# Where the first two weight slabs are split: in pairs 4 to 7 of the attention stage, or in the flush behind the last pair

## The chip, the cores and the metric

The kernel runs on one core of one Trainium2 chip. The metric is the device time of one execution in microseconds (us); for the kernel before it is the median of three runs. A profiled execution, taken apart from these, gives the rows below.

## What is computed

Attention over 32 heads of 576 tokens, then a feed-forward block with layer normalisation, then a gated block with a causal convolution of five taps. All of it is float32.

```python
attn = softmax(rotate(q) @ rotate(k).T / sqrt(64)) @ v        # B=4, H=8, S=576, D=64
x = attn.transpose(0, 2, 1, 3).reshape(4, 576, 512)
xn = (x - mean(x)) / sqrt(var(x) + 1e-6) * g_ln
x = x + maximum(xn @ w_ch1, 0) @ w_ch2                        # 512 -> 2048 -> 512
gate = sigmoid(sum_k conv_w[k] * x shifted by 4 - k tokens)
out = (gate * (x @ w_val)) @ w_out
```

## The kernel before

**Pairs.** The attention stage goes over 16 pairs of heads (`PAIRS`). For each pair TensorE (PE) makes scores, turns the probabilities and multiplies by the values; VectorE (DVE) takes row maxima and copies halves of what was turned; ScalarE (ACT) takes exponentials and copies the rest; GpSimd (POOL) prepares the next pairs' rotated q and k (five operations a pair); SyncE (SP) issues the transfers. The order on each engine is written out by hand in `PE_ORDER`, `ACT_ORDER` and `DVE_ORDER`; steps named "last ..." belong to the pair before. There is a seventeenth round, `pair == PAIRS`, in which only the "last ..." steps are left: the flush. In it PE also turns the first four token tiles of the feed-forward stage ("next turn"), and ACT and DVE write them out as a rounded part and a remainder, `normed_hi` and `normed_lo` ("next evict"). Between pairs all four engines meet at semaphores: DVE's maximum needs PE's scores, ACT's exponential needs the maximum, PE's next scores need the exponential.

**Chunks.** After the flush the other stages run over five chunks of columns (`CHS`: four of 512 tokens, one of 256). In a chunk `up f` (f from 0 to 15) multiplies by 128 columns of `w_ch1` into `ps_h`, ACT and DVE make `h_hi` and `h_lo` of it (`relu`), and `down f` multiplies those by `w_ch2` into the four banks `ps_y`. PE's order is up 0, two residual tiles, up 1, two residual tiles, down 0, up 2, down 1, up 3, down 2, and so on. `down f` waits for `h_lo` of f.

**Slabs.** Each product is made of three matmuls (weight hi by data hi, weight hi by data lo, weight lo by data hi), so each weight has to be split once into hi and lo. A slab is 128 x 1024 float32 (512 KB) of a weight: a DMA lands it, ACT writes hi (for `w_ch1` two activations of 128 x 512, scaled by `g_ln`; for the others one copy of 128 x 1024), and DVE writes lo in the same shapes. The slabs of `w_ch1` are ("up", n), those of `w_ch2` ("down", n). Columns for up 0 to up 3 need ("up", 0) and ("up", 1); those for up 4 to up 7 need ("up", 2) and ("up", 3).

In the kernel before, ("up", 0) and ("up", 1) are the `first_slabs`. SP issues their loads in rounds 2 and 4; ACT splits them in pairs 4 and 6 (one slab, two activations, each time) and DVE one half each in pairs 4, 5, 6 and 7. The other 18 are the late slabs, `FIRST_LATE`, which take turns in three places of the tile `spare` (`late_places[n % 3]`). Slab n may be loaded when slab n - 3 has been split (`late_lo` at n - 2); slabs 0 and 1 are issued behind pair 13's other transfers, slab 2 in the flush, the others in SP's order behind it, with the stores of the last pair's tokens (`store`) and the loads of two token tiles of chunk 1 (`load`) between them. In chunk 0 ACT and DVE take a slab or two behind each `relu`, by `SLABS_AFTER`. All waits and issues of SP are in one queue.

**Names.** L1191 is DVE's reciprocal, once a pair. L1033 and L1207 are the splits on ACT and DVE inside the pairs; L1108 and L1305 those of an "up" slab among the late ones, L1105 and L1302 those of a "down" slab. L1039 and L1231 are "next evict". L1022 is ACT's copy of the attention output `o_t`, which PE's last transposes (L838, L840) need. L898 to L900 are the three matmuls of a product, L908 the residual. L1064 and L1257 are `relu` on ACT and DVE. L524 and L527 store tokens, L550 loads token tiles, L543 lands a late slab.

Of the kernel before, what the change touches and what calls it, by code (L numbers as in the profile page):

```python
# [27 lines left out]
UNITS = 2 * NQ  # L28
# [49 lines left out]
def steps_of(order, pair):  # L78
# [18 lines left out]
UP_SLABS = KT // UP_STEP  # L97
FIRST_SLABS = UP_SLABS
FIRST_LATE = [("down", 0), ("up", 2), ("down", 1), ("up", 3), ("up", 4), ("down", 2), ("up", 5), ("down", 3), ("up", 6),
              ("down", 4), ("up", 7), ("down", 5), ("down", 6), ("down", 7), ("out", 0), ("out", 1), ("value", 0), ("value", 1)]  # L100
SLABS = len(FIRST_LATE)
NATIVE = 2
SLAB_PAIRS = (4, 6)
HALVES = 2
WARM = (3, 3)
# [10 lines left out]
def act_steps(pair):  # L116
    steps = steps_of(ACT_ORDER, pair)
    if pair in SLAB_PAIRS:
        steps = after(steps, ("turn", LOW, 0), ("slab", SLAB_PAIRS.index(pair), 0))
    if pair == PAIRS:  # L120
        steps = after(steps, ("last out", 0, 0), *[("next evict", 0, t) for t in range(NTS[0])])
    return steps


def dve_steps(pair):
    steps = steps_of(DVE_ORDER, pair)

    if pair in SLAB_PAIRS:
        steps = after(steps, ("scores", 1, 4), ("slab", SLAB_PAIRS.index(pair), 0))
    if pair - 1 in SLAB_PAIRS:  # L130
        steps = after(steps, ("scores", 1, 4), ("slab", SLAB_PAIRS.index(pair - 1), 1))
    if pair == PAIRS - 2:
        steps = after(steps, ("turn", HIGH, 0), ("next stats", 0, 0))
        steps = after(steps, ("turn", HIGH, 1), ("next stats", 0, 1))
    if pair == PAIRS - 1:
        steps = after(steps, ("turn", HIGH, 0), ("next scale", 0, 0), ("next scale", 0, 1))
        steps = after(steps, ("turn", HIGH, 1), ("next stats", 0, 2), ("next stats", 0, 3))
        steps = after(steps, ("scores", 1, 4), ("next scale", 0, 2), ("next scale", 0, 3))
    if pair == PAIRS:
        steps = after(steps, ("last turn", TAILS, 4), *[("next evict", 0, t) for t in range(NTS[0])])  # L140
    return steps
# [29 lines left out]
OUT_SLABS = FIRST_LATE.index(("value", 0))  # L171
SLABS_AFTER = ((1, 2), (3,), (4, 5), (6,), (7,), (8,), (9,), (10,), (11,), (12,), (13,), (14,), (15,), (16,), (17,))
FIRST_CHUNK = [("slab", 0)]
for kind, n in CHUNK:
# [27 lines left out]
def program(nc, qk, v, cos, sin, ident, g_ln, w_ch1, w_ch2, w_val, conv_w, w_out, out):  # L202
# [3 lines left out]
    with ExitStack() as ctx:  # L206
# [93 lines left out]

        first_slabs = [up_slab(n) for n in range(FIRST_SLABS)]
        first_places = [spare[:, 2 * S:2 * S + SLAB], x_tok[:, :, :].rearrange("p a n -> p (a n)")]
        whole = {"down": slabs(w_ch2, w2, SLAB // DM), "out": slabs(w_out, wx, SLAB // DM), "value": slabs(w_val, wx, SLAB // DM)}
# [16 lines left out]
        v_loaded = [sem(f"v_loaded{n}") for n in range(2)]  # L320
        slab_landed = [sem(f"slab_landed{n}") for n in range(3)]
        slab_hi = sem("slab_hi")
        slab_lo = sem("slab_lo")
        cleared = sem("cleared")
# [153 lines left out]
        def _(sp):  # L478
# [50 lines left out]

            def land_first(n):  # L530
                weight, hi, _, _ = first_slabs[n]

                sp.wait_ge(scores_ready, 2 * UNITS)
                sp.dma_start(like(first_places[n], hi), weight).then_inc(slab_landed[n], 16)

            def land_late(n):
                at_least(sp, late_lo, n - 2)
                if n == 0:
                    sp.wait_ge(slab_lo, HALVES * FIRST_SLABS)
                if n == 2:  # L540
# [46 lines left out]
            for pair in range(PAIRS):  # L587
# [147 lines left out]
        def _(pe):  # L735
# [253 lines left out]
        def _(act):  # L989
# [38 lines left out]

            def first_part(n):
                _, hi, _, k = first_slabs[n]  # L1030
                act.wait_ge(slab_landed[n], 16)
                for j in range(UP_STEP):
                    act.activation(hi[:, j, :], like(first_places[n], hi)[:, j, :], ACT.Copy,  # L1033
                                   scale=g_tile[:, k + j:k + j + 1]).then_inc(slab_hi, 1)

            def evict(c, t):
                act.wait_ge(x_turned, turned_at(c, t))
                at_least(act, up_done, FT * c)
                act.copy(normed_hi[:, :, t * P:(t + 1) * P],  # L1039
                         turn_bank(c, t)[:, :].rearrange("p (k n) -> p k n", k=KT)).then_inc(normed_hi_ready, 1)  # L1040

            for pair in range(PAIRS + 1):
                for kind, x, y in act_steps(pair):
# [47 lines left out]
            def late_part(c, n):  # L1091
                if n == 0:

                    act.wait_ge(tokens_turned, 2 * PAIRS)
                if n == W2_SLABS:

                    for par in range(2):
                        act.wait_ge(stored[par], 32 * (PAIRS // 2))
                if n == OUT_SLABS:
                    act.wait_ge(wo_saved, 2 * 16)  # L1100
                act.wait_ge(late_landed[n % 3], 16 * (n // 3 + 1))
                _, hi, _, k = late_slabs[n]
                place = like(late_places[n % 3], hi)
                if k is None:
                    act.copy(hi, place).then_inc(late_hi, UP_STEP)  # L1105
                else:
                    for j in range(UP_STEP):
                        act.activation(hi[:, j, :], place[:, j, :], ACT.Copy, scale=g_tile[:, k + j:k + j + 1]).then_inc(late_hi, 1)  # L1108

# [35 lines left out]
        def _(dve):  # L1145
# [57 lines left out]

            def first_part(n, half):
                _, hi, lo, k = first_slabs[n]
                dve.wait_ge(slab_hi, HALVES * n + half + 1)
                dve.scalar_tensor_tensor(out=lo[:, half, :], in0=like(first_places[n], hi)[:, half, :],  # L1207
                                         scalar=g_tile[:, k + half:k + half + 1], in1=hi[:, half, :].bitcast(F32),
                                         op0=ALU.mult, op1=ALU.subtract).then_inc(slab_lo, 1)

            def take_stats(c, t):
# [17 lines left out]
            def evict(c, t):  # L1229
                dve.wait_ge(normed_hi_ready, turned_at(c, t))  # L1230
                dve.tensor_tensor(normed_lo[:, :, t * P:(t + 1) * P], turn_bank(c, t)[:, :].rearrange("p (k n) -> p k n", k=KT),  # L1231
                                  normed_hi[:, :, t * P:(t + 1) * P].bitcast(F32), ALU.subtract).then_inc(normed_lo_ready, 1)

            for pair in range(PAIRS + 1):
                for kind, x, y in dve_steps(pair):
# [61 lines left out]
            def late_part(c, n):  # L1297
                dve.wait_ge(late_hi, UP_STEP * (n + 1))
                _, hi, lo, k = late_slabs[n]
                place = like(late_places[n % 3], hi)  # L1300
                if k is None:
                    dve.tensor_tensor(lo, place, hi.bitcast(F32), ALU.subtract).then_inc(late_lo, 1)  # L1302
                    return
                for j in range(UP_STEP):
                    split = dve.scalar_tensor_tensor(out=lo[:, j, :], in0=place[:, j, :], scalar=g_tile[:, k + j:k + j + 1],  # L1305
                                                     in1=hi[:, j, :].bitcast(F32), op0=ALU.mult, op1=ALU.subtract)
                split.then_inc(late_lo, 1)

# [74 lines left out]
```

## Time and profile before

| | |
|---|---|
| median of 3 runs | 799.05 us (798.75 to 799.05) |
| the profiled execution | 797.57 us |
| its span, first to last instruction | 795.8 us |
| PE busy | 772.4 us, 97% |
| DVE busy | 410.6 us, 52% |
| ACT busy | 310.1 us, 39% |
| POOL busy | 219.4 us, 28% |
| mean granted TensorE clock | 0.991 |

The span is cut into three parts: the pairs up to about 262 us, the flush up to 270 us, and the chunks to the end. 1.8 us of the profiled execution lie outside its span. In the page's timeline each row begins with the start and the duration in us; a bracket at its end is the idle time of that engine ahead of it and what ended that.

### The profile page before, as it was taken

The page shows a single profiled execution, that of the slowest core. Times are in us where ns is not written, and L with a number is a line of the kernel's source. Part 1 is how long each engine was busy: PE and PEld are TensorE (multiplying, and loading weights), DVE is VectorE, ACT ScalarE, POOL GpSimd, SP SyncE. Part 2 cuts the span into 40 slices and gives each one's busy share as a digit, 9 for nine tenths or more (in the row PEclk, how much of TensorE's full clock was granted, in tenths as well). Part 3 has the DMA queues.
Part 4 walks back from the last instruction along what each step waited for, and adds up shares of the span by engine and source line. Part 5 has one row for each costly group of instructions (what it writes and reads, how often), then busy time and mean ns, then how long its engine had stood idle before and what let it go on. Part 6 is the DMA issues. An engine that isn't in the chain of part 4 may idle for free.

```text
span 795.8 us, 13746 instructions
## 1 busy us (share of the span) xinstructions
PE 772.4 (97%) x5500; PEld 603.0 (76%) x5500; DVE 410.6 (52%) x751; ACT 310.1 (39%) x676; POOL 219.4 (28%) x130
## 2 busy tenths in 40 slices
PE   8999989999999999999999999999999999999996
PEld 4566666666666688888888888888888888889995
DVE  4777788777778643443623035622046440147216
ACT  3777776777777533233202123112132111132221
POOL 4999878898961000000001000000000010000002
PEclk8999999999999999999999999999999999999998
DMA  8687765577671643264002440020610030400800
GB/s 221 141 222 188 205 174 153 147 186 194 167 202 48 164 159 105 91 226 106 1 1 106 154 110 2 1 100 32 200 39 1 0 107 27 158 1 1 337 34 27
DMA packets 70735, 90.33 MB, mean 114 GB/s; under 512 B 24080, under 2 KB 52624, under 8 KB 67856
## 3 DMA queue, kind: packets, MB, share of 16 engines
q1 hardware_dynamic: 70240, 88.86, 39.0%
q8 instruction: 44, 0.72, 0.4%
q10 hardware_dynamic: 432, 0.59, 0.2%
q14 instruction: 19, 0.16, 0.1%
HBM read 62.53 MB, written 13.63 MB: 96 GB/s over the span
## 4 chain that ended last, share of the span: by engine, by line
PE 90%; DVE 6%; ACT 2%; issue 1%; DMA 1%; POOL 0%; SPq 0%; ACTq 0%; DVEq 0%; POOLq 0%
PE ps_out L825 10%; PE ps_y L899 8%; PE ps_y L898 8%; PE ps_y L900 8%; PE ps_h L899 8%; PE ps_h L898 8%; PE ps_h L900 8%; PE ps_scores L767 6%; PE ps_ring L898 4%; PE ps_ring L899 4%; PE ps_ring L900 4%; PE ps_turn L794 3%; DVE neg_max L1173 2%; PE ps_scores L769 2%; DVE w_lo L1207 1%
## 5 line engine op out<-in xcount | busy, mean ns | idle before, releaser
L1257 DVE SCALAR_TENSOR_TENSOR h_lo<-ps_h,h_hi 128x512 fp32r<-128x512 f32 (+1 forms) x80 | 51.0, 638 | 292.1 <-ACT h_hi L1064 292.1
L1064 ACT ACTIVATE h_hi<-ps_h 128x512 fp32r<-128x512 f32 (+1 forms) x80 | 44.5, 556 | 304.6 <-PE ps_h L900 304.5
L1009 ACT ACTIVATE probs<-ps_scores,neg_max 128x576 f32<-128x576 f32 (+1 forms) x160 | 118.6, 742 | 62.6 <-DVE neg_max L1173 61.1
L1173 DVE TENSOR_REDUCE neg_max<-ps_scores 128x1 f32<-128x576 f32 (+1 forms) x160 | 119.7, 751 | 44.8 <-PE ps_scores L769 36.2
L898 PE MATMUL ps_h<-normed_hi,w_hi 128*128 128x512 f32 (+1 forms) x320 | 119.7, 374 | 0.0
L899 PE MATMUL ps_h<-normed_lo,w_hi 128*128 128x512 f32 (+1 forms) x320 | 119.2, 373 | 0.0
L900 PE MATMUL ps_h<-normed_hi,w_lo 128*128 128x512 f32 (+1 forms) x320 | 119.2, 373 | 0.0
L898 PE MATMUL ps_y<-h_hi,w_hi 128*128 128x512 f32 (+1 forms) x320 | 118.9, 371 | 0.0
L900 PE MATMUL ps_y<-h_hi,w_lo 128*128 128x512 f32 (+1 forms) x320 | 118.3, 370 | 0.0
L899 PE MATMUL ps_y<-h_lo,w_hi 128*128 128x512 f32 (+1 forms) x320 | 118.3, 370 | 0.0
L689 POOL TENSOR_TENSOR rstd<-moments,eps 128x1 f32<-128x1 f32 x18 | 4.3, 240 | 401.4 <-DVE moments L1221 400.2
L767 PE MATMUL ps_scores<-moved 64*128 64x288 f32 (+1 forms) x420 | 90.0, 320 | 3.9 <-ACT probs L1009 3.9
L769 PE MATMUL ps_scores<-parts 64*128 64x288 f32 (+1 forms) x420 | 90.0, 320 | 0.0
L767 PEld LDWEIGHTS ps_scores<-moved 64*128 64x128 f32 (+1 forms) x420 | 57.1, 175 | 34.0 <-ACT probs L1009 17.3
L825 PE MATMUL ps_out<-pt,v_main 128*64 128x288 f32 x512 | 79.5, 421 | 1.1 <-ACT o_t L1022 0.6
L900 PEld LDWEIGHTS ps_h<-normed_hi,w_lo 128*128 128x128 f32 x320 | 60.2, 188 | 11.6
L899 PEld LDWEIGHTS ps_h<-normed_lo,w_hi 128*128 128x128 f32 x320 | 60.3, 188 | 11.3
L898 PEld LDWEIGHTS ps_h<-normed_hi,w_hi 128*128 128x128 f32 x320 | 60.3, 188 | 11.1
L898 PEld LDWEIGHTS ps_y<-h_hi,w_hi 128*128 128x128 f32 x320 | 60.4, 189 | 10.5
L899 PEld LDWEIGHTS ps_y<-h_lo,w_hi 128*128 128x128 f32 x320 | 60.4, 189 | 10.5
L900 PEld LDWEIGHTS ps_y<-h_hi,w_lo 128*128 128x128 f32 x320 | 60.4, 189 | 10.3
L769 PEld LDWEIGHTS ps_scores<-parts 64*128 64x128 f32 (+1 forms) x420 | 57.1, 175 | 0.0
(147 smaller groups left out, 1356.2 us busy)
## 6 DMA issues: line engine op xcount, KB each, us to landing
moved<-parts SPq DMA_DIRECT2D x28, 432.0 KB, 5.7
raw<-in_qk SPq DMA_DIRECT2D x15, 576.0 KB, 6.9
swapped<-in_qk SPq DMA_DIRECT2D x60, 144.0 KB, 5.3
spare<-in_w_ch SPq DMA_DIRECT2D x15, 512.0 KB, 3.8
v_main<-in_v SPq DMA_DIRECT2D x32, 128.0 KB, 2.4
x_scratch<-tokens SPq DMA_DIRECT2D x16, 256.0 KB, 2.4
wx_hi<-wo_hi_scratch SPq DMA_DIRECT2D x4, 1024.0 KB, 4.7
wx_lo<-wo_lo_scratch SPq DMA_DIRECT2D x4, 1024.0 KB, 8.4
```

What stands on the lines that cost most here:

```text
L767: pe.matmul(ps_scores[h][0:rows, 0, 0:NC], moved[par][across, a, start:start + rows], moved[par][across, b, S:], start=opens, stop=closes)
L769: last_one = pe.matmul(ps_scores[h][0:rows, 1, 0:NC], parts[par][native, a, start:start + rows], parts[par][native, b, S + NC:], start=ope ...
L794: last_low = pe.transpose(ps_turn[LOW][:, (n - 1) * TAIL:n * TAIL], p[low, keys[n - 1]:keys[n - 1] + P], id_sb[low, low])
L825: last_one = pe.matmul(ps_out[h * D:(h + 1) * D, 0:NC], lhs, pt[:, block_, cols], start=(n == 0), stop=(n == FULL))
L898: pe.matmul(out_, w_hi, hi, start=opens, stop=False)
L899: pe.matmul(out_, w_hi, lo, start=False, stop=False)
L900: return pe.matmul(out_, w_lo, hi, start=False, stop=closes)
L1009: act.activation(p[0:rows, h, :].rearrange("p (c n) -> p c n", c=2), ps_scores[h][0:rows, :, 0:NC], ACT.Exp, bias=neg_max[0:rows, par, t, ...
L1064: act.activation(h_hi[:, f % 2, 0:CHS[c]], ps_h[f % 2][:, 0:CHS[c]], ACT.Relu).then_inc(h_hi_ready, 1)
L1173: dve.tensor_reduce(neg_max[0:rows, pair % 2, t, h:h + 1], ps_scores[h][0:rows, :, 0:NC], AX.XY, ALU.max, negate=True).then_inc(max_ready, 1)
L1207: dve.scalar_tensor_tensor(out=lo[:, half, :], in0=like(first_places[n], hi)[:, half, :], scalar=g_tile[:, k + half:k + half + 1], in1=hi[ ...
L1257: dve.scalar_tensor_tensor(out=h_lo[:, f % 2, 0:CHS[c]], in0=ps_h[f % 2][:, 0:CHS[c]], scalar=0.0, in1=h_hi[:, f % 2, 0:CHS[c]].bitcast(F3 ...
```

## The change

The two first slabs become numbers 0 and 1 of the late slabs, and all others move up by two. Their loads in rounds 2 and 4 and their splits in pairs 4 to 7 are gone; both are split in the flush. The number of slabs in all, 20, and the arithmetic are unchanged.

```diff
-FIRST_LATE = [("down", 0), ("up", 2), ("down", 1), ("up", 3), ("up", 4), ("down", 2), ("up", 5), ("down", 3), ("up", 6),
+FIRST_LATE = [("up", 0), ("up", 1), ("down", 0), ("up", 2), ("down", 1), ("up", 3), ("up", 4), ("down", 2), ("up", 5), ("down", 3), ("up", 6),
...
-SLAB_PAIRS = (4, 6)
-HALVES = 2
+FLUSH_SLABS = 2
...
 def act_steps(pair):
-    if pair in SLAB_PAIRS:
-        steps = after(steps, ("turn", LOW, 0), ("slab", SLAB_PAIRS.index(pair), 0))
     if pair == PAIRS:
+        steps = after(steps, ("last turn", LOW, 4), ("slab", 0, 0))
         steps = after(steps, ("last out", 0, 0), *[("next evict", 0, t) for t in range(NTS[0])])
+        steps = after(steps, ("last sums", 0, 0), ("slab", 1, 0))
...
 def dve_steps(pair):
-    if pair in SLAB_PAIRS:
-        steps = after(steps, ("scores", 1, 4), ("slab", SLAB_PAIRS.index(pair), 0))
-    if pair - 1 in SLAB_PAIRS:
-        steps = after(steps, ("scores", 1, 4), ("slab", SLAB_PAIRS.index(pair - 1), 1))
     if pair == PAIRS:
-        steps = after(steps, ("last turn", TAILS, 4), *[("next evict", 0, t) for t in range(NTS[0])])
+        steps = after(steps, ("last turn", TAILS, 4), ("slab", 0, 0), *[("next evict", 0, t) for t in range(NTS[0])], ("slab", 1, 0))
...
-SLABS_AFTER = ((1, 2), (3,), (4, 5), (6,), (7,), (8,), (9,), (10,), (11,), (12,), (13,), (14,), (15,), (16,), (17,))
-FIRST_CHUNK = [("slab", 0)]
+SLABS_AFTER = ((3, 4), (5,), (6, 7), (8,), (9,), (10,), (11,), (12,), (13,), (14,), (15,), (16,), (17,), (18,), (19,))
+FIRST_CHUNK = [("slab", 2)]
...
             def land_late(n):
                 at_least(sp, late_lo, n - 2)
                 if n == 0:
-                    sp.wait_ge(slab_lo, HALVES * FIRST_SLABS)
+                    sp.wait_ge(scores_ready, 2 * UNITS)
...
             def up(c, f):
-                if c == 0 and f == 0:
-                    pe.wait_ge(slab_lo, HALVES * FIRST_SLABS)
...
                 for k in range(KT):
+                    if c == 0 and f == 0 and k % UP_STEP == 0:
+                        pe.wait_ge(late_lo, FIRST_LATE.index(("up", k // UP_STEP)) + 1)
```

On ACT, in the flush, from the last `pt` copy to the first split of chunk 0; w1 is `w_ch1`, w2 is `w_ch2`. Before:

```order
L1016 COPY pt<-ps_turn0 128x8x64
L1022 COPY o_t<-ps_out 128x288
L1039 CAST normed_hi<-ps_h0 128x4x128
...
L1027 ACTIVATE safe_sums<-sums 128x10
L1022 COPY o_t<-ps_out 128x288
L1105 CAST w2_hi<-spare 128x1024
```

After:

```order
L997 COPY pt<-ps_turn0 128x8x64
L1033 ACTIVATE w1_hi<-spare,g_ln 128x512 x2
L1003 COPY o_t<-ps_out 128x288
L1013 CAST normed_hi<-ps_h0 128x4x128
...
L1008 ACTIVATE safe_sums<-sums 128x10
L1033 ACTIVATE w1_hi<-spare,g_ln 128x512 x2
L1003 COPY o_t<-ps_out 128x288
L1030 CAST w2_hi<-spare 128x1024
```

One slab now stands ahead of the first copy of `o_t`, the other ahead of the second.

On DVE, at the same place, from the last piece of `pt` to the split of ("down", 0). Before:

```order
L1180 COPY pt<-ps_turn2 128x64
L1231 TENSOR_TENSOR normed_lo<-ps_h0,normed_hi 128x4x128
...
L1231 TENSOR_TENSOR normed_lo<-ps_y1,normed_hi 128x4x128
L1191 RECIPROCAL inv<-safe_sums 128x10
L1196 TENSOR_TENSOR tokens<-ps_out,inv 128x512
L1200 TENSOR_TENSOR tokens<-ps_turn2,inv 64x128
L1302 TENSOR_TENSOR w2_lo<-spare,w2_hi 128x1024
```

After:

```order
L1154 COPY pt<-ps_turn2 128x64
L1209 SCALAR_TENSOR_TENSOR w1_lo<-spare,g_ln,w1_hi 128x512 x2
L1198 TENSOR_TENSOR normed_lo<-ps_h0,normed_hi 128x4x128
...
L1198 TENSOR_TENSOR normed_lo<-ps_y1,normed_hi 128x4x128
L1209 SCALAR_TENSOR_TENSOR w1_lo<-spare,g_ln,w1_hi 128x512 x2
L1165 RECIPROCAL inv<-safe_sums 128x10
L1170 TENSOR_TENSOR tokens<-ps_out,inv 128x512
L1174 TENSOR_TENSOR tokens<-ps_turn2,inv 64x128
L1206 TENSOR_TENSOR w2_lo<-spare,w2_hi 128x1024
```

The second slab's remainder stands ahead of the last pair's tokens, which SP stores.

On SP, from the late slab issued in the flush on; in_w_ch1 and in_w_ch2 are the two weights. Before:

```order
L543 DMA spare<-in_w_ch2 128x2x512 [waits x_turned]
L524 DMA x_scratch<-tokens 128x4x128 [waits tokens_ready]
L527 DMA x_scratch<-tokens 64x128 [waits tokens_ready]
L543 DMA spare<-in_w_ch1 128x2x512 [waits late_slab_lo]
L550 DMA x_tok<-x_scratch 64x4x128 [waits stored1,stored0,x_turned]
...
L550 DMA x_tok<-x_scratch 128x4x128 [waits stored1,stored0,x_turned]
L543 DMA spare<-in_w_ch1 128x2x512 [waits late_slab_lo]
L543 DMA spare<-in_w_ch2 128x2x512 [waits late_slab_lo]
```

After:

```order
L526 DMA spare<-in_w_ch2 128x2x512 [waits x_turned]
L513 DMA x_scratch<-tokens 128x4x128 [waits tokens_ready]
L516 DMA x_scratch<-tokens 64x128 [waits tokens_ready]
L526 DMA spare<-in_w_ch1 128x2x512 [waits late_slab_lo]
L533 DMA x_tok<-x_scratch 64x4x128 [waits stored1,stored0,x_turned]
...
L533 DMA x_tok<-x_scratch 128x4x128 [waits stored1,stored0,x_turned]
L526 DMA spare<-in_w_ch2 128x2x512 [waits late_slab_lo]
L526 DMA spare<-in_w_ch1 128x2x512 [waits late_slab_lo] x2
```

The transfers look nearly alike, but each now carries the slab that the transfer two places earlier carried: the one in the flush was ("down", 1) and is ("down", 0); the one behind the stores was ("up", 3) and is ("up", 2); the two behind the token tiles were ("up", 4) and ("down", 2) and are ("down", 1) and ("up", 3).

## Rows read from the trace of the kernel before

**Rows 1.** Windows: stretch, length, busy us of PE, PEld, DVE, ACT, POOL, PEclk, DMA, GB/s

```profile
300.00:350.00 50.00, 50.00 (x223) 40.77 (x222) 18.89 (x25) 14.21 (x20) 1.48 (x4) 1.00 0.39 127
```

**Rows 2.** Timeline of DVE: the reciprocals of five pairs

```profile
69.48 0.21 DVE L1191 RECIPROCAL inv<-safe_sums 128x10 f32<-128x10 f32 x1
85.09 0.20 DVE L1191 RECIPROCAL inv<-safe_sums 128x10 f32<-128x10 f32 x1
...
151.72 0.21 DVE L1191 RECIPROCAL inv<-safe_sums 128x10 f32<-128x10 f32 x1
166.70 0.21 DVE L1191 RECIPROCAL inv<-safe_sums 128x10 f32<-128x10 f32 x1
```

**Rows 3.** Instructions on tile w_lo: min/median/max ns, first and last start

```profile
L1207 DVE SCALAR_TENSOR_TENSOR w_lo<-spare,g_ln,w_hi x2: 2495/2504/2514, 87.5 to 104.0; 128x512 fp32r<-128x512 f32 x2
```

**Rows 4.** Timeline of POOL, in pairs with and without a slab

```profile
86.29 3.15 POOL L676 TENSOR_TENSOR parts<-raw,zeros 128x1152 fp32r<-128x1152 f32 x1 [2.31 <-PE ps_scores L769]
...
167.90 2.63 POOL L676 TENSOR_TENSOR parts<-raw,zeros 128x1152 fp32r<-128x1152 f32 x1 [1.39 <-PE ps_scores L769]
```

**Rows 5.** Timeline of ACT in the flush and at the start of chunk 0

```profile
265.83 0.40 ACT L1022 COPY o_t<-ps_out 128x288 f32<-128x288 f32 x1 [2.44 <-PE ps_out L825]
...
268.04 0.25 ACT L1027 ACTIVATE safe_sums<-sums 128x10 f32<-128x10 f32 x1
269.05 0.40 ACT L1022 COPY o_t<-ps_out 128x288 f32<-128x288 f32 x1 [0.77 <-PE ps_out L825]
...
273.61 1.33 ACT L1108 ACTIVATE w_hi<-spare,g_ln 128x512 fp32r<-128x512 f32 x2
274.84 1.04 ACT L1105 CAST w_hi<-spare 128x1024 fp32r<-128x1024 f32 x1
```

**Rows 6.** Timeline of DVE in the flush and at the start of chunk 0

```profile
266.75 1.29 DVE L1231 TENSOR_TENSOR normed_lo<-ps_h,normed_hi 128x512 fp32r<-128x512 f32 x2 [3.72 <-ACT normed_hi L1039]
...
270.30 0.69 DVE L1196 TENSOR_TENSOR tokens<-ps_out,inv 128x512 f32<-128x512 f32 x1 [0.95 <-PE ps_turn L840]
...
274.97 1.42 DVE L1305 SCALAR_TENSOR_TENSOR w_lo<-spare,g_ln,w_hi 128x512 fp32r<-128x512 f32 x2 [0.53 <-ACT w_hi L1108]
276.30 1.22 DVE L1302 TENSOR_TENSOR w_lo<-spare,w_hi 128x1024 fp32r<-128x1024 f32 x1
277.44 0.68 DVE L1257 SCALAR_TENSOR_TENSOR h_lo<-ps_h,h_hi 128x512 fp32r<-128x512 f32 x1
```

**Rows 7.** Timeline of PE: last transposes, a weight load in up 0, start of down 1

```profile
269.51 0.66 PE L838 MATMUL ps_out<-ident,o_t 128*128 128x128 f32 x4 [0.49 <-ACT o_t L1022]
...
271.29 0.19 PEld L898 LDWEIGHTS ps_h<-normed_hi,w_hi 128*128 128x128 f32 x1
...
283.00 0.39 PE L898 MATMUL ps_y<-h_hi,w_hi 128*128 128x512 f32 x1
```

**Rows 8.** Timeline of SP: last store, the slab behind it, token tiles, the next slab

```profile
271.42 0.52 SPq L527 DMA_DIRECT2D x_scratch<-tokens  x1
272.76 0.37 SPq L543 DMA_DIRECT2D spare<-in_w_ch  x1
273.24 1.99 SPq L550 DMA_DIRECT2D x_tok<-x_scratch  x3
...
276.41 0.38 SPq L543 DMA_DIRECT2D spare<-in_w_ch  x1
```

**Rows 9.** DMA issues from 276 to 277 us: KB each, us to landing

```profile
spare<-in_w_ch SPq DMA_DIRECT2D x1, 512.0 KB, 5.3
```

**Rows 10.** Windows (columns as in the first group) of the flush and chunk 0

```profile
264.00:268.00 4.00, 3.41 (x29) 2.15 (x28) 1.25 (x3) 2.17 (x5) 0.00 (x0) 1.00 0.86 248
...
279.00:280.00 1.00, 1.00 (x6) 0.81 (x6) 0.94 (x2) 0.02 (x1) 0.00 (x0) 1.00 0.95 287
```

**Rows 11.** Window near the end, and the longest wait of PE before it

```profile
780.00:790.00 10.00, 5.76 (x27) 5.79 (x28) 7.86 (x17) 2.61 (x7) 1.91 (x3) 0.66 0.00 1
...
PE ps_y L898 <- DVE x_lo L1339: 4.6, 1, 4.6
```

More of the change, by code:

```diff
@@ L97 @@
 UP_SLABS = KT // UP_STEP
-FIRST_SLABS = UP_SLABS
-FIRST_LATE = [("down", 0), ("up", 2), ("down", 1), ("up", 3), ("up", 4), ("down", 2), ("up", 5), ("down", 3), ("up", 6),
+FIRST_LATE = [("up", 0), ("up", 1), ("down", 0), ("up", 2), ("down", 1), ("up", 3), ("up", 4), ("down", 2), ("up", 5), ("down", 3), ("up", 6),
               ("down", 4), ("up", 7), ("down", 5), ("down", 6), ("down", 7), ("out", 0), ("out", 1), ("value", 0), ("value", 1)]
@@ L299, in up_slab @@
             return w_ch1.rearrange("(t p) n -> p t n", p=P)[part], w1[0][part], w1[1][part], k
-        first_slabs = [up_slab(n) for n in range(FIRST_SLABS)]
-        first_places = [spare[:, 2 * S:2 * S + SLAB], x_tok[:, :, :].rearrange("p a n -> p (a n)")]
         whole = {"down": slabs(w_ch2, w2, SLAB // DM), "out": slabs(w_out, wx, SLAB // DM), "value": slabs(w_val, wx, SLAB // DM)}
@@ L320, in program @@
         v_loaded = [sem(f"v_loaded{n}") for n in range(2)]
-        slab_landed = [sem(f"slab_landed{n}") for n in range(3)]
-        slab_hi = sem("slab_hi")
-        slab_lo = sem("slab_lo")
         cleared = sem("cleared")
@@ L528, in store @@
                              tokens_of[par][0:TAIL, FULL, :]).then_inc(stored[par], 16)
[L530 to L534, printed above, removed]
             def land_late(n):
@@ L597, in _ @@
                     load_v(pair + 1)
-                if pair + 2 in SLAB_PAIRS:
-                    land_first(SLAB_PAIRS.index(pair + 2))
                 if pair == PAIRS - 4:
-                    sp.wait_ge(slab_lo, HALVES * FIRST_SLABS)
+                    sp.wait_ge(scores_ready, 2 * UNITS)
                     for t in range(NTS[0]):
@@ L914, in up @@
                     pe.wait_ge(normed_lo_ready, tiles_before(c + 1))
-                if c == 0 and f == 0:
-                    pe.wait_ge(slab_lo, HALVES * FIRST_SLABS)
-                elif c == 0 and f % UP_TILES == 0:
+                if c == 0 and f and f % UP_TILES == 0:
                     last_slab = ("up", (f // UP_TILES + 1) * UP_SLABS - 1)
@@ L1027, in guard_sums @@
                 act.activation(safe_sums[:, :, :], sums[:, pair % 2, :, :], ACT.Copy, bias=1e-9).then_inc(sums_ready, 1)
[L1029 to L1034, printed above, removed]
             def evict(c, t):
@@ L1040, in evict, with late_part @@
                          turn_bank(c, t)[:, :].rearrange("p (k n) -> p k n", k=KT)).then_inc(normed_hi_ready, 1)
+            def late_part(c, n):
+                if n == FLUSH_SLABS:
+                    act.wait_ge(tokens_turned, 2 * PAIRS)
+                if n == W2_SLABS:
+                    for par in range(2):
+                        act.wait_ge(stored[par], 32 * (PAIRS // 2))
+                if n == OUT_SLABS:
+                    act.wait_ge(wo_saved, 2 * 16)
+                act.wait_ge(late_landed[n % 3], 16 * (n // 3 + 1))
+                _, hi, _, k = late_slabs[n]
+                place = like(late_places[n % 3], hi)
+                if k is None:
+                    act.copy(hi, place).then_inc(late_hi, UP_STEP)
+                else:
+                    for j in range(UP_STEP):
+                        act.activation(hi[:, j, :], place[:, j, :], ACT.Copy, scale=g_tile[:, k + j:k + j + 1]).then_inc(late_hi, 1)
             for pair in range(PAIRS + 1):
@@ L1056, in _ @@
                     elif kind == "slab":
-                        first_part(x)
+                        late_part(0, x)
                     elif kind == "next evict":
@@ L1089, in copy_out @@
                 act.copy(gate[:, d, 0:CHS[c]], ps_ring[d % 2][:, 0:CHS[c]]).then_inc(out_copied, 1)
[L1091 to L1108, printed above, removed]
             def part_last(c, k):
@@ L1202, in tokens @@
                                       inv[0:TAIL, FULL, :].unsqueeze(2).broadcast_to([TAIL, 2, D]), ALU.mult).then_inc(tokens_ready, 1)
[L1204 to L1209, printed above, removed]
             def take_stats(c, t):
@@ L1232, in evict, with late_part @@
                                   normed_hi[:, :, t * P:(t + 1) * P].bitcast(F32), ALU.subtract).then_inc(normed_lo_ready, 1)
+            def late_part(c, n):
+                dve.wait_ge(late_hi, UP_STEP * (n + 1))
+                _, hi, lo, k = late_slabs[n]
+                place = like(late_places[n % 3], hi)
+                if k is None:
+                    dve.tensor_tensor(lo, place, hi.bitcast(F32), ALU.subtract).then_inc(late_lo, 1)
+                    return
+                for j in range(UP_STEP):
+                    split = dve.scalar_tensor_tensor(out=lo[:, j, :], in0=place[:, j, :], scalar=g_tile[:, k + j:k + j + 1],
+                                                     in1=hi[:, j, :].bitcast(F32), op0=ALU.mult, op1=ALU.subtract)
+                split.then_inc(late_lo, 1)
             for pair in range(PAIRS + 1):
@@ L1244, in _ @@
                     elif kind == "slab":
-                        first_part(x, y)
+                        late_part(0, x)
                     elif kind == "next stats":
@@ L1295, in part_gated @@
                                   ALU.subtract).then_inc(gated_lo_ready, 1)
[L1297 to L1307, printed above, removed]
             def part_last(c, k):
```

## The prediction

> **What bounds the kernel now.** I read the page's busy times first: PE has 97% of the span, all others 52% or less. Then the windows: in the chunks PE is busy without a gap, 50.00 of 50.00 us [rows 1], so nothing off PE costs time there unless PE is made to wait. That leaves the pairs, so I went down DVE's timeline and took the start of the reciprocal, which comes once a pair, as a clock. From 151.72 to 166.70 us a pair takes 14.98 us. From 69.48 to 151.72 there are five pairs in 82.24 us, 16.45 each [rows 2]; these five are the ones that hold the splits of the two first slabs. PE, ACT and DVE wait for one another inside a pair, so work put on either of the last two lengthens the pair, though neither is full.
>
> **What is removed.** Five pairs at 14.98 would take 74.90 us; the splits cost 82.24 - 74.90 = 7.34 us. The first of the five, with only ACT's two activations in it (1.33 us for the like pair at 273.61 [rows 5]), is 85.09 - 69.48 = 15.61 long, 0.63 too much; both ACT slabs are then 1.26, and the four halves on DVE the other 6.08, 1.52 each. One half is dear because in the pairs it takes 2.50 us [rows 3], where two of the same form take 1.42 in chunk 0 [rows 6]. POOL is at work beside it, and its operation of that moment takes 3.15 us against 2.63 in a pair without a slab [rows 4]: the two engines hold each other up. The two loads in rounds 2 and 4 go too; I price them at nothing, since no wait on a transfer shows there. If the pairs come down to 14.98, what could be late next is POOL, whose lead shrinks; but at 14.98 it still waits 1.39 us a pair for PE [rows 4]. So I take the whole 7.34.
>
> **The first slab in the flush (0.0 us).** ACT stands idle for 2.44 us ahead of its first `o_t` copy, DVE for 3.72 us ahead of `normed_lo` at 266.75 [rows 5, 6]. ACT's free time runs from 263.39 to 265.83; the two activations, 1.33 us, end at 264.72. DVE starts 1.36 us after ACT (274.97 - 273.61) and needs 1.42 us, so 264.75 to 266.17. Both are covered, ACT by 1.1 us, DVE by 0.6 us. Were that cover gone, the excess would go one to one onto the flush. The data were issued in pair 13, long before.
>
> **The second slab in the flush (0.43 us).** ACT's turn comes behind the sums, 268.04 + about 0.21 = 268.25. The next instruction after such a pair of activations starts 1.23 us later (274.84 - 273.61), so `o_t` is copied at 269.48, not 269.05: 0.43 us late [rows 5]. Behind it wait PE's last transposes, which already ended a wait of 0.49 us on that copy [rows 7], and behind them all of chunk 0. So PE enters up 0 0.43 us later. DVE writes the second slab's remainder at 268.25 + 1.36 = 269.61 to 271.03. PE asks for it at the third product, whose weight load was at 271.29 [rows 7] and is now at 271.72: covered by 0.7 us. Here I take 1.42 us for two halves, not twice 2.50, since POOL is idle there (0.00 us [rows 10]); at 2.50 the remainder would end at 274.6 and PE would stand 2.9 us, which I keep as a bound.
>
> **What the moved slabs do (1.42 us).** DVE's tokens now come behind that remainder: reciprocal at 269.61 + 1.33 = 270.94, the token multiply 0.25 later at 271.19, not 270.30 [rows 6]. SP's stores are 0.89 us late, the last at 272.31 + 0.52 = 272.83. The slab behind them was held by a semaphore to 272.76 [rows 8] and now follows the stores: 272.85, 0.1 us late. That slab is now ("up", 2), which used to wait ready in its place, and the next one behind the token tiles is ("down", 1), which used to be there too. ("down", 1) therefore travels in the transfer that was issued at 276.41 and took 5.3 us, landing at 281.7 [rows 8, 9]. SP can now issue it at once behind the token tiles, near 275.5 (273.24 + 1.99 [rows 8], and 0.2 of lateness and spacing). But the DMA engines are at 0.95 share in this stretch [rows 10], still working on what was issued earlier, so an earlier issue gives no earlier slot. I take the old landing, moved by the 0.1 to 0.2 us of the stores: 281.9.
>
> Behind that landing a queue has formed. On ACT and on DVE relu 1 stands behind ("down", 1). DVE's part of a "down" slab starts about 1.07 us after ACT's copy begins (the copy is 1.04 [rows 5]), then 1.14 us to the next instruction (277.44 - 276.30), then `h_lo` 0.68 [rows 6]: 281.9 + 1.07 + 1.14 + 0.68 + 0.06 for the semaphore = 284.85. PE reaches down 1, which needs this `h_lo`, at 283.00 + 0.43 = 283.43 [rows 7]. It waits 1.42 us. ACT's relu 1 itself (282.9 to 283.5) is not the last. After this the slack returns: relu 2 ends near 286.8 and is wanted at 290.5, and ("up", 3), split near 286, is wanted by up 4 at 293. Two more late slabs cost nothing for this reason.
>
> The Trainium skill bears on the slot. DMA: Bandwidth & Descriptors, section Queues, rings and completion order, says that each DMA engine consumes the descriptors of one queue in ring order. By that rule ("down", 1) goes only when the token tiles are through, near 281.9, and the sum has 1.42; by the row's 5.3 us counted from the earlier issue it would land at 280.8 and the sum would have 0.32. The trace of before agrees with a full queue (share 0.95) but cannot show the order.
>
> **Sum.** -7.34 + 0.43 + 1.42 = -5.49 us. The profiled execution, 797.57, would be 792.1, its span 795.8 would be 790.3. The median is 799.05, 1.48 above the profiled one; I carry the difference over: 799.05 - 5.49 = 793.6.
>
> **Rivals.**
> A, the early slot: ("down", 1) lands 5.3 us after the new issue, at 280.8; PE waits 0.32. For it: the issue is 0.9 us earlier. Against: the busy DMA. 799.05 - 7.34 + 0.43 + 0.32 = 792.5.
> B, the shared slot: ("down", 1) and ("up", 3) are now issued together, and if they share the engines, the first lands as late as the second. 0.524 MB at 287 GB/s [rows 10] is 1.8 us more: 795.4.
> C, the clock: PE now stands 0.92 us before its last transposes and 1.42 us before down 1. At the end of the kernel a wait of 4.6 us is followed by a window in which the granted clock averages 0.66 over 10 us [rows 11], that is 6.8 us at the 1.2 GHz level. The same in chunk 0 would lose 3.4 us: 797.0. Against: the longer of the new waits is a third of that one, the two are 13 us apart, and the clock stays at 1.00 beside the flush's present gaps (PE busy 3.41 of 4.00 us [rows 10]); it decides only if a new wait comes near 4.6 us. TensorE: Matmul & The Clock Gate, Part 1, of the Trainium skill says that an idle array falls back from 2.4 to 1.2 GHz. By that rule this rival is the outcome once an idle stretch is long enough, and the row near the end agrees, at 4.6 us.
> D, slower: the five pairs stay long. POOL would have to be their bound; then nothing is saved and the costs stay, 799.05 + 1.85 = 800.9. It decides once less than 1.85 of the 7.34 us come back, that is if the five pairs stay above 16.1 us. For it: POOL has five operations of 2.63 us in each pair, 13.2 us [rows 4]. Against: the pair right behind the five runs at 14.98 with the same POOL work [rows 2].
> E, no cost at all: every new wait is hidden, 799.05 - 7.34 = 791.7. Against: the `o_t` copy is on PE's path already.
>
> **Chances and range.** The forecast 0.60, with its own range 793.0 to 794.2; A 0.13; B 0.13; C 0.05; D 0.04; E 0.05. A, the forecast and B hold 0.86, so the range is 792.0 to 795.5, which leaves out C, D, E and the bound of 2.9 us. Changes under 0.2%, 1.6 us, can't be told from none. All but D are faster by more, also if two of the costs meet; I give D's half-way form (some of the pairs stay long) a part of the rest: faster 0.94, same 0.03, slower 0.03.
>
> **What would show it.** The reciprocals from pair 3 on should stand 14.97 to 14.99 us apart. In the flush ACT's second `o_t` copy should have no idle time ahead of it and stand 1.2 us behind the first activation of slab 1; PE's wait for it should be about 0.9 us. DVE's two halves of a slab should take 1.42 in the flush. PE should have one wait in chunk 0, of about 1.4 us, ahead of down 1, on DVE's `h_lo`, with ACT's copy of ("down", 1) released by its transfer; the slab behind the stores should make ACT wait too, without a cost. The granted clock should be 1.00 from 262 to 300 us. The prediction is wrong if the pairs stay above 15, if a half takes 2.5 us in the flush, or if PE waits in chunk 0 at another step than down 1.

## The result, and the profile after

The changed kernel takes 791.17 us (median of 4 runs, 790.81 to 791.64), the kernel before 799.05 beside it (798.75 to 803.34): a ratio of 0.9891, 95% interval 0.9860 to 0.9922. That is 7.9 us less, where I had forecast 5.5 and a range down to 792.0: the direction was right, the time lies 0.8 us below my range.

The two profiled executions, 797.57 and 791.08 us, are 6.49 us apart. DVE's timeline gives the pairs again; the rows are the start and length of the reciprocal, to be read against [rows 2].

```profile
69.13 0.21 DVE L1165 RECIPROCAL inv<-safe_sums 128x10 f32<-128x10 f32 x1
84.09 0.21 DVE L1165 RECIPROCAL inv<-safe_sums 128x10 f32<-128x10 f32 x1
...
143.99 0.20 DVE L1165 RECIPROCAL inv<-safe_sums 128x10 f32<-128x10 f32 x1
158.96 0.20 DVE L1165 RECIPROCAL inv<-safe_sums 128x10 f32<-128x10 f32 x1
```

The five pairs take 143.99 - 69.13 = 74.86 us, 14.97 each, not 82.24. POOL still waits for PE in each of them, 1.35 us in this row against 1.39 before [rows 4]:

```profile
160.14 2.64 POOL L657 TENSOR_TENSOR parts<-raw,zeros 128x1152 fp32r<-128x1152 f32 x1 [1.35 <-PE ps_scores L750]
```

ACT in the flush and at the start of chunk 0, to be read beside [rows 5]; L1033 is now the split of any "up" slab, L1003 the copy of `o_t`, L1030 the split of a "down" slab, L1057 relu:

```profile
255.53 1.33 ACT L1033 ACTIVATE w_hi<-spare,g_ln 128x512 fp32r<-128x512 f32 x2
258.08 0.40 ACT L1003 COPY o_t<-ps_out 128x288 f32<-128x288 f32 x1 [1.21 <-PE ps_out L806]
...
260.28 0.26 ACT L1008 ACTIVATE safe_sums<-sums 128x10 f32<-128x10 f32 x1
260.40 1.36 ACT L1033 ACTIVATE w_hi<-spare,g_ln 128x512 fp32r<-128x512 f32 x2
261.62 0.42 ACT L1003 COPY o_t<-ps_out 128x288 f32<-128x288 f32 x1
...
270.42 1.34 ACT L1033 ACTIVATE w_hi<-spare,g_ln 128x512 fp32r<-128x512 f32 x2 [4.11 <-DMA spare<-in_w_ch]
273.88 1.05 ACT L1030 CAST w_hi<-spare 128x1024 fp32r<-128x1024 f32 x1 [2.13 <-DMA spare<-in_w_ch]
```

The first slab leaves 1.21 us of the gap free. The second leaves no idle time ahead of the second `o_t` copy. Then two slabs make ACT wait for their transfers, 4.11 and 2.13 us. DVE, beside [rows 6]:

```profile
256.90 1.42 DVE L1209 SCALAR_TENSOR_TENSOR w_lo<-spare,g_ln,w_hi 128x512 fp32r<-128x512 f32 x2 [1.63 <-ACT w_hi L1033]
259.00 1.29 DVE L1198 TENSOR_TENSOR normed_lo<-ps_h,normed_hi 128x512 fp32r<-128x512 f32 x2 [0.68 <-ACT normed_hi L1013]
...
274.97 1.23 DVE L1206 TENSOR_TENSOR w_lo<-spare,w_hi 128x1024 fp32r<-128x1024 f32 x1 [1.76 <-ACT w_hi L1030]
276.11 0.68 DVE L1236 SCALAR_TENSOR_TENSOR h_lo<-ps_h,h_hi 128x512 fp32r<-128x512 f32 x1
```

Two halves take 1.42 us. PE waits in two places, beside [rows 7]:

```profile
262.10 0.66 PE L819 MATMUL ps_out<-ident,o_t 128*128 128x128 f32 x4 [0.83 <-ACT o_t L1003]
...
276.85 0.50 PE L879 MATMUL ps_y<-h_hi,w_hi 128*128 128x512 f32 x1 [1.10 <-DVE h_lo L1236]
```

0.83 us, not 0.49, ahead of the last transposes, and 1.10 ahead of down 1, where there was none. The transfer of ("down", 1), from its issue on SP; then its landing, beside [rows 8, 9]:

```profile
267.79 0.50 SPq L526 DMA_DIRECT2D spare<-in_w_ch  x1
...
spare<-in_w_ch SPq DMA_DIRECT2D x1, 512.0 KB, 6.0
```

Lined up at one step after another, the two traces give the whole account. The first reciprocal is 0.35 us earlier (39.17, before 39.52), the one at the end of pair 14 7.75 earlier (250.39, before 258.14), relu 0 on ACT 7.41 (265.71, before 273.12), relu 3 and every relu after it 6.05 (282.69, before 288.74), the end of the span 6.5. So: -0.35 at the start, which the change doesn't touch; -7.40 in the pairs; +0.34 in the flush; +1.36 at down 1; -0.45 at the very end, also untouched. The change itself is the three terms between, -5.70 us, where I had -5.49.

### The profile page after: what moved, and what is told of

It reads as the page before. It is cut to its first block, busy times and chain, and to the rows that moved or that the text cites. A ratio compares the mean times of both kernels' runs of the same rounds, so it can differ in the third digit from the quotient of the medians.

```text
span 789.3 us, 13746 instructions
## 1 busy us (share of the span) xinstructions
PE 770.3 (98%) x5500; PEld 601.5 (76%) x5500; DVE 404.2 (51%) x751; ACT 310.7 (39%) x676; POOL 216.1 (27%) x130
## 4 chain that ended last, share of the span: by engine, by line
PE 91%; DMA 3%; DVE 3%; ACT 1%; issue 1%; SPq 0%; ACTq 0%; DVEq 0%
PE ps_out L806 11%; PE ps_y L879 8%; PE ps_y L880 8%; PE ps_y L881 8%; PE ps_h L879 8%; PE ps_h L880 8%; PE ps_h L881 8%; PE ps_scores L748 7%; PE ps_turn L775 4%; PE ps_ring L879 4%; PE ps_ring L880 4%; PE ps_ring L881 4%; PE ps_scores L750 2%; PE ps_turn L780 1%; DMA wx_lo<-wo_lo_scratch 1%
## 5 line engine op out<-in xcount | busy, mean ns | idle before, releaser
L1057 ACT ACTIVATE h_hi<-ps_h 128x512 fp32r<-128x512 f32 (+1 forms) x80 | 44.5, 556 | 298.8 <-PE ps_h L881 298.7
```

The source lines that it names most:

```text
L1057: act.activation(h_hi[:, f % 2, 0:CHS[c]], ps_h[f % 2][:, 0:CHS[c]], ACT.Relu).then_inc(h_hi_ready, 1)
```

## The experiments

Twelve kernels, each timed beside the kernel before. A "half" is one instruction of DVE's part of an "up" slab, 128 x 512; it is "dear" where it takes 2.5 us. Two theories stood for what the traces did not explain, the timed runs being 7.9 us apart and the change being worth 5.7: N, scatter; C, the clock of TensorE falls behind the dear halves in most executions, but did not in the one that was profiled.

**The two kernels again (e1, e2).** No edit.

> The kernel before, unchanged, timed against itself. Theory N (noise): the executions of this kernel scatter, and the first three at 798.75 to 799.05 lay above its own usual time, of which the profiled 797.57 is one sample; then its runs here spread over 1 us or more and some lie at 797.5. Theory C (clock): the long pairs leave PE idle, and in most executions outside the profile TensorE's granted clock is low for a while longer; then the runs stay at 799.0 and their mean granted clock is below the 0.991 of the profiled one.

> The changed kernel, unchanged. The two profiled executions differ by 6.5 us, of which 5.7 lie between the first pair and the end of chunk 0. Theory N: the runs differ by 5.7 to 6.5 us once both kernels have many runs on one chip, so 791.0 to 792.0 here against 797.3 to 797.8. Theory C: they differ by 7.5 to 8 us again, 791.2 against 799.0.

Measured: the kernel before 799.76 us (797.68 to 803.89, 12 runs; ratio 0.9989, interval 0.9972 to 1.0006), the changed one 794.21 (791.06 to 795.51, 6 runs; ratio 0.9910, 0.9889 to 0.9932). Both theories missed: N had medians of 797.3 to 797.8 and 791.0 to 792.0, C had 799.0 and 791.2. Both kernels scatter, over more than either said. The new profile of the kernel before shows two causes. The first is in pair 7. DVE's reciprocals of pairs 6 and 7, which stood 16.50 us apart:

```profile
138.84 0.21 DVE L1191 RECIPROCAL inv<-safe_sums 128x10 f32<-128x10 f32 x1
...
156.87 0.21 DVE L1191 RECIPROCAL inv<-safe_sums 128x10 f32<-128x10 f32 x1
```

18.03 us. The windows of this pair (length, busy us of PE, PEld, DVE, ACT, POOL, then PEclk, DMA share, GB/s):

```profile
142.00:144.00 2.00, 1.49 (x14) 0.66 (x12) 2.00 (x3) 0.63 (x3) 1.92 (x2) 1.00 0.43 97
144.00:146.00 2.00, 1.23 (x14) 1.13 (x15) 1.98 (x4) 1.38 (x4) 2.00 (x1) 0.93 0.28 61
146.00:148.00 2.00, 2.00 (x12) 0.85 (x10) 0.76 (x1) 1.45 (x4) 2.00 (x2) 0.50 0.23 52
148.00:150.00 2.00, 2.00 (x30) 1.52 (x28) 0.52 (x1) 0.50 (x3) 2.00 (x2) 0.72 0.94 195
```

Behind the half that starts at 141.22 PE is busy 2.72 of 4 us, its longest wait in them 0.69 us; then it works at the 1.2 GHz level until 149, and the pair is 1.53 us longer. So theory C has its mechanism, in one pair of four and not in every run: the other three pairs of this profile have the same thin stretch, and the clock stays. The other cause is at the start, in both kernels. DVE's last instruction for the first q, and POOL's first, in the same profile of the kernel before:

```profile
11.76 3.00 DVE L1167 TENSOR_TENSOR tokens<-raw,swapped 128x448 f32<-128x448 f32 x1
```
```profile
11.67 2.61 POOL L666 TENSOR_TENSOR raw<-raw,cos 128x1152 f32<-128x1152 f32 x1 [9.81 <-DMA swapped<-in_qk]
```

The two TENSOR_TENSOR ahead of DVE's, of the same shape, take 0.62 each; this one began 0.09 us after POOL and ended 0.48 after POOL's end. The first reciprocal is then at 43.15 us, not 39.5. The profile of the changed kernel here has it too (42.95, where the first one had 39.17). I call this the late start.

**The slab behind relu 1 (e3).**

```diff
-SLABS_AFTER = ((3, 4), (5,), (6, 7), (8,), (9,), (10,), (11,), (12,), (13,), (14,), (15,), (16,), (17,), (18,), (19,))
+SLABS_AFTER = ((3,), (4, 5), (6, 7), (8,), (9,), (10,), (11,), (12,), (13,), (14,), (15,), (16,), (17,), (18,), (19,))
```

> The changed kernel with the slab (down, 1) moved from behind up 0 to behind up 1, so that relu 1 on ACT and DVE no longer stands behind a slab that has not landed. Theory: the wait of 1.10 us ahead of down 1 comes only from this order, so it goes, and the time falls by 1.1 to 1.4 us against the changed kernel. Rival: the transfer is the bound and the wait moves to up 4 or down 2, with less than 0.5 us gained.

790.05 us (789.66 to 792.92, 5 runs; ratio 0.9872, 0.9853 to 0.9892). In its trace PE has no wait in chunk 0 and relu 3 follows relu 0 by 15.63 us, as in the kernel before (15.62) and not as in the changed one (16.98); relu 1 starts on ACT at 271.25 and the second "down" slab waits behind it to 273.71 at no cost. Four of its five runs lie at 789.66 to 790.06, where the changed kernel's lower runs lie at 790.8 to 791.7: 1.1 to 1.6 us. So the wait at down 1 came from the order: the transfer, which lands 0.5 us sooner behind relu 0 than in the changed kernel, would have taken back only a part of it.

**The transfer ahead of the token tiles (e4).**

```diff
             land_late(3)
+            land_late(4)
             load(1, 0)
             load(1, 1)
-            for n in range(4, SLABS):
+            for n in range(5, SLABS):
```

> The changed kernel with SyncE issuing the slab (down, 1) ahead of the two token tiles of chunk 1. Theory (the queue's transfers are served in the order of issue): it lands 1.5 to 2.5 us earlier, near 271.5 us and not 273.8, ACT no longer waits for it, and PE's wait ahead of down 1 goes: 1.1 to 1.4 us gained. Rival (transfers in flight share the engines): it lands within 0.7 us of before and at most 0.5 us is gained.

793.88 us (790.53 to 794.16, 6 runs; ratio 0.9902, 0.9882 to 0.9923): no gain shows over the changed kernel of the same set (794.21), whose runs scatter as widely. ACT in its trace, which has the late start and runs 4.03 us behind that of the changed kernel in the flush (262.11 against 258.08 for the first `o_t` copy):

```profile
274.99 1.34 ACT L1034 ACTIVATE w_hi<-spare,g_ln 128x512 fp32r<-128x512 f32 x2 [4.66 <-DMA spare<-in_w_ch]
277.09 1.05 ACT L1031 CAST w_hi<-spare 128x1024 fp32r<-128x1024 f32 x1 [0.76 <-DMA spare<-in_w_ch]
```

Taken back by 4.03, ("up", 2) is there at 270.96, 0.5 later, and ("down", 1) at 273.06, 0.8 earlier. PE's wait at down 1 is 0.27 us, not 1.10. Both theories had a part: ("down", 1), issued ahead of the token tiles, lands sooner, by 0.8 us and not by 1.5 to 2.5; and ("up", 2), with this transfer right behind it, lands later.

**DVE's part put back (d1, d2), and ACT's (d4).** Four instructions of the form of the halves in the changed kernel, at two places of the pair; and four activations. They read tables and write into `w_ch1`'s parts before these are computed, so nothing uses what they make.

```diff
+    if pair in (4, 5, 6, 7):
+        steps = after(steps, ("scores", 1, 4), ("extra", pair - 4, 0))
```
```diff
+    if pair in (4, 5, 6, 7):
+        steps = after(steps, ("turn", TAILS, 2), ("extra", pair - 4, 0))
```
```diff
+    if pair in (4, 6):
+        steps = after(steps, ("turn", LOW, 0), ("extra", pair - 4, 0))
```

> The changed kernel with four extra DVE instructions put back where the halves of the first slabs stood, at the end of pairs 4 to 7: same operation and shapes, both inputs in SBUF (the cosine and sine tables), written into the remainder of w_ch1 before it is computed. Nothing else is put back. All theories: each lengthens its pair to about 16.5 us, 6.1 us in sum. Theory C (clock, now from the trace of the kernel before, in which a 16.5 us pair became 18.03 with TensorE at the 1.2 GHz level for some 3.4 us): the profile or the timed runs show such falls again, so the runs spread by 1.5 us and more above their lowest. Theory N: the lowest stands 6.1 above the changed kernel's lowest, and the spread is that of the changed kernel.

> The same four instructions, one step list earlier: ahead of the reciprocal, when POOL waits for PE's scores, not behind the last maximum, when POOL has just started. Theory P (VectorE waits for POOL's instruction to end): each takes 0.75 us and not 2.5, a pair grows by 0.75 or less, 3.0 us or less in sum, and no clock falls. Rival: the instruction is dear in the pairs whatever POOL does, 2.5 us each and 6 us in sum.

> The changed kernel with ACT's two pairs of activations put back into pairs 4 and 6, reading a table and writing where w_ch1's rounded part is written again later; nothing on DVE. Theory: the 0.63 us of a pair with ACT's part alone holds for both, so +1.26 us, with pairs 4 and 6 at 15.6. Rival: ACT's part only cost anything beside DVE's, +0.6 or less.

Measured, for d1, d2 and d4: 801.05 (798.75 to 803.55, 12 runs; ratio 1.0015, 0.9992 to 1.0039), 796.19 (794.15 to 797.63, 12 runs; 0.9942, 0.9919 to 0.9966) and 793.07 (791.94 to 799.44, 12 runs; 0.9929, 0.9905 to 0.9954). The instructions' own rows (min/median/max ns) in d1, then in d2:

```profile
L1216 DVE SCALAR_TENSOR_TENSOR w_lo<-cos,g_ln,sin x4: 2496/2510/2517, 86.8 to 137.8; 128x512 fp32r<-128x512 f32 x4
```
```profile
L1216 DVE SCALAR_TENSOR_TENSOR w_lo<-cos,g_ln,sin x4: 743/743/744, 85.1 to 132.0; 128x512 fp32r<-128x512 f32 x4
```

The same instruction, 2.51 us when it starts 1.2 us behind one of POOL's (86.80 behind 85.62) and 0.743 when POOL waits. The pairs of d2 grow to 15.63 to 15.65, 0.66 each, 2.6 in sum; its lowest timed run is 3.3 us above the changed kernel's first lowest, 790.81, and why it is not 2.6 is open. Those of d1 are 16.51, 18.01, 16.51 and 16.50: again one of four with the clock down, in these windows (columns as above):

```profile
104.00:106.00 2.00, 1.58 (x16) 0.74 (x12) 2.00 (x3) 0.71 (x3) 1.92 (x2) 1.00 0.39 90
106.00:108.00 2.00, 1.16 (x13) 1.05 (x14) 2.00 (x5) 1.30 (x4) 2.00 (x1) 0.89 0.34 74
108.00:110.00 2.00, 2.00 (x12) 1.09 (x12) 0.82 (x2) 1.29 (x4) 2.00 (x2) 0.50 0.21 47
```

So the halves alone bring the loss back, and the falls with it: d1 is level with the kernel before, and its lowest run, 798.75, is 7.9 us above 790.81, where theory N had 6.1. In d4 pairs 4 and 6 are 15.62, +0.65 each, as read from [rows 2]; its 12 runs spread widely, up to 799.44, and I don't know why: its profile has no fall in the pairs.

**Both slabs in the first gap of the flush (f1).**

```diff
-        steps = after(steps, ("last turn", LOW, 4), ("slab", 0, 0))
+        steps = after(steps, ("last turn", LOW, 4), ("slab", 0, 0), ("slab", 1, 0))
...
-        steps = after(steps, ("last sums", 0, 0), ("slab", 1, 0))
```

and the same on DVE, ahead of the evictions.

> The changed kernel with both slabs split in the first gap of the flush, ahead of ACT's first copy of o_t and of DVE's normed_lo. ACT's gap there is 2.44 us and four activations take 2.57. Theory: PE's wait ahead of its last transposes goes back from 0.83 to 0.5 us and the time falls by 0.3; DVE's tokens and the stores come 0.9 us earlier. Rival: ACT and DVE then run late into the evictions and nothing is gained.

791.28 us (790.43 to 794.45, 6 runs; ratio 0.9894, 0.9857 to 0.9932). The timed runs can't tell 0.3 us. The trace can: PE's wait for `o_t` is 0.49 again, and at down 1 it is 0.19, since the stores and all transfers behind them are earlier. So the gain in the trace is more than the 0.3 I expected: relu 3 follows relu 0 by 16.11 us, not 16.98.

**Without the late start (s1 to s4).** All four have one wait more, so that POOL can't start ahead of DVE's last instruction for the first q:

```diff
+            pool.wait_ge(first_prepared, 9)
             for pair in range(1, PAIRS):
                 prepare(pair)
```

s1 is the kernel before with it, s2 the changed kernel, s3 the changed kernel with the edits of e3 and f1 as well, s4 the kernel before with DVE's halves where d2 had them:

```diff
-        steps = after(steps, ("scores", 1, 4), ("slab", SLAB_PAIRS.index(pair), 0))
+        steps = after(steps, ("turn", TAILS, 2), ("slab", SLAB_PAIRS.index(pair), 0))
```

> The kernel before with one wait added: POOL begins with the second pair only when DVE has finished the first pair's rotated q. The reason: in the profiles with the first reciprocal near 43 us and not 39.5, a DVE instruction of 0.62 us took 3.0 because POOL had started just ahead of it. Theory S: this start alone makes the upper of the two clusters that all kernels show, so the cluster above 802 us goes. Theory C (clock falls behind the dear halves): the remaining runs still spread from about 797 in steps of 1.5 us, 3 us or more between lowest and highest. Rival: the spread left is under 1 us, and the falls seen in two profiles are rare.

> The changed kernel with the same wait. Theory S and C together: no dear halves, no slow start, so the runs lie within 1.5 us, near 791, and the difference of the medians of the two gated kernels is 5.7 us plus 1.5 for each fall of the clock in the kernel before, 7 to 8.5 in all. Rival: the difference is 5.7 and the rest was scatter of the start alone.

> The candidate for the fastest: the changed kernel with the wait on POOL, with both slabs in the first gap of the flush, and with the slab (down, 1) behind up 1. Theory: 0.3 us from PE's last transposes and 1.1 to 1.4 from the wait ahead of down 1, so 1.4 to 1.7 below the gated changed kernel, near 789.5. Rival: the two overlap, since the first alone already cut the wait ahead of down 1 to 0.2 us, but not their sum: same figure, 1.4.

> The gated kernel before with DVE's four halves ahead of the reciprocal, when POOL waits, and nothing moved to the flush. Theory: each half takes 0.75 us, the four pairs grow by 0.66 and not 1.52, 3.4 us less in sum, and no clock falls behind them, so median 4 to 6 us below the gated kernel before, and a narrow spread. Rival: halves at 0.75 us but the same spread, so the falls come from elsewhere.

| kernel | median, lowest to highest (runs) | ratio to before, interval |
|---|---|---|
| s1, before with the wait | 798.80, 796.43 to 800.20 (12) | 0.9977, 0.9955 to 0.9999 |
| s2, changed with the wait | 791.47, 790.90 to 793.17 (6) | 0.9892, 0.9858 to 0.9926 |
| s3, changed, e3 and f1 | 789.89, 789.47 to 790.78 (6) | 0.9871, 0.9841 to 0.9902 |
| s4, before, halves moved | 793.97, 793.06 to 794.36 (6) | 0.9920, 0.9889 to 0.9950 |

The kernel before without the wait had 63 timed runs beside the experiments; 19 lie between 802.37 and 804.29 us, and none of s1's 12 is above 800.20. So the late start makes the upper group. What is left in s1 still spreads by 3.8 us. Its profile has the pairs at 15.61, 16.51, 17.12 (a half and ACT's slab), 16.48 and 18.04, the last with the granted clock at 0.50 from 142 to 144 us. s4, with halves of 0.74 us, spreads by 1.3 us and is 4.83 below s1; its five pairs are 78.82 us long, those of s1 83.76, 4.94 apart, of which 1.5 is that fall. The kernels before and after, both with the wait, differ by 798.80 - 791.47 = 7.33 us. s2's runs spread by 2.3 us, where 1.5 was expected: one, 793.17, stands apart, and I don't know why. s3 is the fastest kernel, 1.58 below s2.

Over all profiles: of the four executions with dear halves, one (the first) had no fall in the pairs, three (e1, d1, s1) had one each; in the ten profiles without them (the changed kernel, e2 to e4, d2, d4, f1, s2 to s4) there is none. All 16 pairs with a dear half have the same thin stretch, from 3.16 to 7.16 us behind the reciprocal, with PE busy 2.71 to 2.74 of 4 us; in the changed kernel, d2 and s4 it is 4.00 of 4. The fall followed in 3 of the 16.

That the timed runs fall in the same way is inferred, since they have no trace. The 44 of those 63 runs that lie below the upper group form three more: 796.5 to 798.2, 798.4 to 799.4 and, overlapping it, 799.1 to 801.4, about 1.5 us from middle to middle. Their mean granted clock is 0.991 to 0.994 in the first and 0.989 in the second, as one fall would make it; in the third it is 0.991 to 0.994 again, which falls alone don't explain. The three runs shown first, 798.75 to 799.05, lie in the second.

## Why the prediction was wrong, point by point

**The pairs.** In the traces right, 7.40 us for 7.34, and the price of a half as well: the run d2 shows that POOL makes it dear. In the measured time this term was mis-sized. The halves also take the clock down, 1.53 us each time, once in each of three later profiles (e1, d1, s1), and the one profile I worked from had no such fall. The step that failed is the last line of the sum, "The median is 799.05, 1.48 above the profiled one; I carry the difference over". I took that 1.48 us for something both kernels share. It is near one fall, 1.53 (that the runs shown first had one each is inferred), and a fall belongs to the work that the change removes: 797.57 + 1.53 = 799.10, against a median of 799.05, and the changed kernel's profiled execution, 791.08, is at its median. The removed term should have been 7.34 + 1.48 = 8.82. The two kernels with the wait bear this out without the profile: 7.33 us apart, with costs of 0.34 + 1.36 = 1.70 in the trace, they leave about 9.0 for what was removed.

With 8.82 and my own costs the sum is 799.05 - 8.82 + 1.85 = 792.1, just inside my range; with the measured costs of 1.70, 791.9. The other 0.8 us are luck: the profiled executions differ by 6.49 - 5.70 = 0.79 at the start and the end, which the change does not touch. The timed runs had luck of their own: the four first runs of the changed kernel lie at 790.81 to 791.64, where four of the six in e2 lie at 793.85 to 795.51.

**The first slab.** Right: covered on both engines; ACT has 1.21 us left (forecast 1.1), DVE 0.68 (0.6).

**The second slab.** Right in kind: ACT has no idle time ahead of `o_t`, PE is 0.34 us late (0.43). ACT's instructions follow each other closer than I spaced them, 0.12 us behind the start of the sums.

**The moved slabs.** Right place, wait and releaser: down 1, on DVE's `h_lo`, behind ("down", 1). It cost 1.36 us (1.42). In the time of the trace before, which runs 7.75 us behind where the flush begins, ("down", 1) was issued at 267.79 + 7.75 = 275.5 (275.5) and landed 6.0 us later, near 281.5; forecast 281.9, rival A 280.8. It lies between the two, nearer the forecast.

**The rule on the queue.** The ring order of DMA: Bandwidth & Descriptors, section Queues, rings and completion order, in the Trainium skill, gave 281.9. The trace of the changed kernel agrees in the main: the transfer was issued 0.9 us earlier (275.5, not 276.41) and landed only 0.2 earlier (281.5, not 281.7). But e4 shows that order of issue does not settle the landing: one more transfer behind ("up", 2) took its landing from 5.3 to 5.9 us after issue.

**The rivals.** A, B, D and E did not happen. E's price, 791.7, is the nearest of all to 791.17, but by accident: both costs that it denies are in the trace. C, the clock, I looked for in the changed kernel, where it stayed at 1.00 from 262 to 300 us. It was at work in the kernel before. I had the sign of its effect the wrong way round.

## What to carry to other kernels

A price read from one profiled execution is that of this execution. When the median of the timed runs lies above it by more than their spread, profile it again before carrying the difference over, and ask which part of the kernel it belongs to; if it belongs to what is removed, it is a gain. And when an instruction takes three times its usual time, look at what the neighbour engine started just before: moving it by 2 us into that engine's wait can be worth as much as moving it out of the stage (s4 has 4.83 of the 7.33 us).

## What the runs showed of the hardware

- A DVE instruction with both inputs in SBUF that starts behind a running POOL instruction ends 0.5 us behind the end of that one: 0.62 us became 3.00 (e1), 0.743 became 2.51 (d1). POOL can pay too: beside a dear half its operation takes 3.15 us, for 2.63 [rows 4]. The page SBUF — State Buffer of the Trainium skill, section Who interferes with whom, names a pair of ports shared by DVE and POOL (GpSimd) as an exclusive lock, for which a DVE instruction with two SBUF inputs contends with a POOL instruction that reads SBUF. The rows agree that DVE's waits for POOL's; that POOL's, which came first, is lengthened as well stands as measured.
- The granted clock of TensorE fell to the 1.2 GHz level after a stretch in which PE never stood idle for longer than 0.69 us, only thinly busy: 2.72 of 4 us (e1). After the like stretch of 13 other pairs it stayed. Each fall cost 1.5 us.
- A race of two engines at the start puts the first reciprocal 3.6 to 3.8 us later (43.15 against 39.52, 42.95 against 39.17). It turns on 0.2 us: in e3 POOL began 0.15 us behind DVE's instruction, which took 0.63; in e1, e2, e4 and f1 it began 0.05 to 0.20 ahead, and DVE's took 2.89 to 3.04. One wait on POOL (s1 to s4) settles it.
